# First chunks of batches 1 to 3 turned through memory, batch 0's loads in order of items, last weights split a step later

**Profiler page.** The page is one execution under the profiler, slowest core; times in us unless marked ns, Lnnn a source line. Parts: engine busy times, 40 slices in busy tenths (PEclk is TensorE's granted clock), DMA queues, the critical chain, the costliest instruction groups (busy, mean ns, idle before and its releaser), DMA issues.

```text
span 1413.9 us, 22191 instructions
## 1 busy us (share of the span) xinstructions
PE 1357.6 (96%) x8676; PEld 1213.1 (86%) x8676; DVE 816.2 (58%) x1493; ACT 529.6 (37%) x957; POOL 348.9 (25%) x280
## 2 busy tenths in 40 slices
PE   7688699999999999999999999999999999999998
PEld 6576599899888888988888898998888989899887
DVE  4674777764444568764534578775445555555443
ACT  3354344433444344343434334344423232222222
POOL 3242155522212154532212145441200000000000
PEclk9799899999999999999999999999999999999999
DMA  8647455554345375455355364554332133221200
GB/s 210 149 138 226 130 144 160 138 123 138 103 141 156 95 185 140 120 135 150 88 153 151 102 175 127 147 136 139 101 101 75 34 72 90 75 56 42 60 16 23
DMA packets 277715, 167.72 MB, mean 119 GB/s; under 512 B 189920, under 2 KB 246244, under 8 KB 277372
## 3 DMA queue, kind: packets, MB, share of 16 engines
q1 hardware_dynamic: 256780, 137.40, 37.7%
q10 hardware_dynamic: 20832, 28.91, 6.6%
HBM read 99.01 MB, written 67.24 MB: 118 GB/s over the span
## 4 chain that ended last, share of the span: by engine, by line
PE 88%; DVE 7%; issue 2%; DMA 2%; ACT 0%; SPq 0%; POOL 0%; DVEq 0%; POOLq 0%; ACTq 0%
PE all_bank L104 15%; PE all_bank L105 15%; PE all_bank L106 15%; PE all_bank L1263 12%; PE all_bank L1265 12%; PE all_bank L1264 12%; PE all_bank L1176 1%; PE all_bank L1175 1%; PE all_bank L1105 1%; PE all_bank L1279 1%; DVE all_bank L973 1%; DMA all_in<-in_x 1%; DVE all_chunks L997 1%; DMA pre_in<-in_x 1%; DVE all_turned_lo L984 1%
## 5 line engine op out<-in xcount | busy, mean ns | idle before, releaser
L1263 PE MATMUL all_bank<-all_w_parts,all_hidden_hi 128*128 128x256 f32 x1568 | 441.4, 282 | 0.0
L1264 PE MATMUL all_bank<-all_w_parts,all_hidden_lo 128*128 128x256 f32 x1568 | 440.3, 281 | 0.0
L1265 PE MATMUL all_bank<-all_w_parts,all_hidden_hi 128*128 128x256 f32 x1568 | 440.3, 281 | 0.0
L990 DVE SCALAR_TENSOR_TENSOR all_hidden_lo<-all_bank,all_hidden_hi 128x512 fp32r<-128x512 f32 (+1 forms) x400 | 269.8, 680 | 287.5 <-ACT all_hidden_hi L754 286.9
L754 ACT ACTIVATE all_hidden_hi<-all_bank 128x512 fp32r<-128x512 f32 (+1 forms) x400 | 236.0, 590 | 442.7 <-PE all_bank L106 438.8
L104 PE MATMUL all_bank<-all_turned_lo,all_w_parts 128*128 128x512 f32 (+1 forms) x800 | 314.9, 394 | 17.1 <-DVE all_turned_lo L984 15.6
L105 PE MATMUL all_bank<-all_turned_hi,all_w_parts 128*128 128x512 f32 (+1 forms) x800 | 313.5, 392 | 0.0
L106 PE MATMUL all_bank<-all_turned_hi,all_w_parts 128*128 128x512 f32 (+1 forms) x800 | 313.3, 392 | 0.0
L1263 PEld LDWEIGHTS all_bank<-all_w_parts,all_hidden_hi 128*128 128x128 f32 x1568 | 295.3, 188 | 2.9 <-issue 0.7
L1264 PEld LDWEIGHTS all_bank<-all_w_parts,all_hidden_lo 128*128 128x128 f32 x1568 | 295.6, 189 | 2.0
L1265 PEld LDWEIGHTS all_bank<-all_w_parts,all_hidden_hi 128*128 128x128 f32 x1568 | 295.4, 188 | 0.0
(11 more groups left out here) (118 smaller groups left out, 1416.3 us busy)
## 6 DMA issues: line engine op xcount, KB each, us to landing
all_chunks<-tokens_scr SPq DMA_DIRECT2D x24, 512.0 KB, 5.3
out_y<-all_chunks SPq DMA_DIRECT2D x24, 512.0 KB, 3.1
x_scr<-all_xn SPq DMA_DIRECT2D x23, 512.0 KB, 2.9
all_blocks<-x_scr SPq DMA_DIRECT2D x184, 64.0 KB, 2.7
u_scr<-all_chunks SPq DMA_DIRECT2D x19, 512.0 KB, 3.7
all_blocks<-u_scr SPq DMA_DIRECT2D x152, 64.0 KB, 2.8
all_in<-a_scr SPq DMA_DIRECT2D x42, 224.0 KB, 3.6
c_scr<-all_out ACTq DMA_DIRECT2D x42, 224.0 KB, 3.0
```

Source lines behind the costliest of these rows:

```text
L990: dve.scalar_tensor_tensor(hidden_lo[:, m, 0:w], ring[e % 4][:, 0:w], 0.0, hidden_hi[:, m, 0:w].bitcast(F32), ALU.max, ALU.subtract).then_ ...
L1263: pe.matmul(to, hidden_hi[:, m, token], lo, start=m == 0, stop=False)
L1264: pe.matmul(to, hidden_lo[:, m, token], hi, start=False, stop=False)
L1265: done = pe.matmul(to, hidden_hi[:, m, token], hi, start=False, stop=m == M - 1)
```

**Starting point.**

| what | value |
|---|---|
| time, median of 3 (range) | 1416.26 us (1415.05 to 1416.53) |
| the profiled execution: time, span | 1415.73 us, 1413.9 us |
| TensorE busy, instructions | 1357.6 us (96%), 8676 |
| VectorE, ScalarE, GpSimd busy | 58%, 37%, 25% |
| TensorE on the chain that ended last | 88% |
| mean granted TensorE clock | 0.984 |
| eight TensorE transposes of chunk 2, on the chain | 0.88 us |
| transposes of chunks on TensorE (L1240) | 40, in five chunks |
| batch 0's rows, on the chain: one item every | 1.60 us |
| one ScalarE copy of a 112x512 bank | 0.60 us |

**Reference program.**

```python
X = np.fft.rfft(x, axis=1)                           # a filter along the sequence
x = np.fft.irfft(X * (filt_r + 1j * filt_i)[None], n=3136, axis=1)
h = (x.transpose(0, 2, 1) @ U @ V).transpose(0, 2, 1)      # mixing of tokens, rank 32
u = x + h
x = u + np.maximum(u @ w1_a, 0) @ w2_a               # block a: 256 -> 1024 -> 256
mu, var = x.mean(-1, keepdims=True), x.var(-1, keepdims=True)
xn = (x - mu) / np.sqrt(var + 1e-6) * gain
out = x + np.maximum(xn @ w1_b, 0) @ w2_b            # block b: 256 -> 1024 -> 256
```

**Change tried.** Four things move.

- Chunks 6, 12 and 18 are mixed one place earlier (place 8) and are turned through memory: stored at place 10, loaded at place 13, transposed by VectorE at place 15. Chunk 2 still goes through TensorE.
- In batch 0's middle stage the loads of `a_w` 5 to 13 no longer stand behind V, the last filters, U and the copies; the last filters go out between them, V behind them.
- ScalarE rounds V in the rows loop (items 3 to 9) and no longer in the middle stage.
- The second late weight matrix is split at t = 1, places 4 to 7, and no longer at t = 0, places 12 to 15; TensorE waits for it ahead of block b's second product at t = 1. Chunk 2's tokens are loaded at place 8.

```diff
@@ -180,7 +180,12 @@
 
 
 def by_memory(x, c):
-    return c < CHUNKS - 2 if x == "x" else c > 0 and mixed_early(c)
+    return c < CHUNKS - 2 if x == "x" else c > 0 and c != 2
+
+
+def turned_at(c):
+
+    return 3 if mixed_late(c) and by_memory("u", c) else 1
 
 
 def stored_earlier(x, c):
@@ -469,17 +474,18 @@
                     load_f(1, n)
                 load_w(3)
                 load_w(4)
+                for i in range(A_W, PAIRS):
+                    load_w(i)
+                    if i < A_W + 4:
+                        load_f(2, i - A_W)
+                    if i == 9:
+                        sp.dma_start(w_turned, dft_4_turned).then_inc(u_loaded, 16)
+                        sp.dma_start(u_raw, U.rearrange("(p m) r -> p (m r)", m=H)).then_inc(u_loaded, 16)
+                    if i == 11:
+                        load_raw(1)
+                        sp.dma_start(copies[:], copies_in).then_inc(const_loaded, 16)
                 for k in range(4):
                     sp.dma_start(v_raw[k * RANK:(k + 1) * RANK], V).then_inc(v_loaded, 16)
-                for n in range(4):
-                    load_f(2, n)
-                sp.dma_start(w_turned, dft_4_turned).then_inc(u_loaded, 16)
-                sp.dma_start(u_raw, U.rearrange("(p m) r -> p (m r)", m=H)).then_inc(u_loaded, 16)
-                sp.dma_start(copies[:], copies_in).then_inc(const_loaded, 16)
-                for i in range(A_W, PAIRS):
-                    load_w(i)
-                    if i == 11:
-                        load_raw(1)
                 load_raw(0)
                 sp.dma_start(gains[:], gain.rearrange("(k p) -> p k", p=128), allow_slow_non_contiguous=True).then_inc(gains_loaded, 16)
                 sp.wait_ge(x_summed, PAIRS)
@@ -582,19 +588,21 @@
                     if t == 0 and p == 10:
                         load_late(1)
                     c = t + 1
-                    if mixed_early(c + 1) and p == 8:
-                        load_tokens(c + 1)
-                    if mixed_late(c) and p == 7:
+                    if mixed_late(c) and p == (8 if c == 2 else 6):
                         if c == 2:
                             sp.wait_ge(late_split, 2 * M)
                         else:
                             all_out_stored(use(0, c // PER_BATCH + 1, 0))
                         load_tokens(c)
+                    if mixed_early(c + 1) and p == 8:
+                        load_tokens(c + 1)
                     if t and p == 1 and by_memory("x", t - 1):
                         load_blocks("x", t - 1)
                     if mixed_early(c) and p == 2:
                         store_turn("u", c)
-                    if mixed_early(c) and p == 8:
+                    if mixed_late(c) and by_memory("u", c) and p == 10:
+                        store_turn("u", c)
+                    if c < CHUNKS and by_memory("u", c) and p == (8 if mixed_early(c) else 13):
                         load_blocks("u", c)
                     if by_memory("x", t) and p == PLACES - 1:
                         store_turn("x", t)
@@ -638,14 +646,14 @@
                             first = 4 * (2 * (i - 3) + u)
                             done = act.activation(turned[:, :, first:first + 4, :], c_bank(i - 3, u).rearrange("d (k c m) -> d k c m", k=KB, c=4), ACT.Copy)
                         done.then_inc(c_copied, 1)
-                    if 8 <= i < 9 + PER_BATCH:
-                        round_v(i - 8)
                 act.wait_ge(c_copied, PAIRS)
                 for i in range(2):
                     round_c(i)
                 for i in range(PAIRS):
                     if i + 2 < PAIRS:
                         round_c(i + 2)
+                    if 3 <= i < 4 + PER_BATCH:
+                        round_v(i - 3)
                     wait(act, a_out_stored[i % A_OUT], 16 * (i // A_OUT))
                     act.wait_ge(rows_summed, i + 1)
                     act.activation(a_out[i % A_OUT], bank[i % 2][:P, :], ACT.Copy).then_inc(rows_copied, 1)
@@ -778,7 +786,7 @@
                         round_hidden("b", t - 1, 2 * p + 1)
                     transform(g + 8 + p)
                 for i in range(4):
-                    if t + 1 < CHUNKS and i == 1:
+                    if t + 1 < CHUNKS and i == turned_at(t + 1):
                         round_turned("u", t + 1)
                     if t < CHUNKS and i == 1:
                         act.wait_ge(var_ready, t + 1)
@@ -1055,19 +1063,19 @@
                         rest_of_turned("x", t - 1)
                     if t < CHUNKS and i % 2 and i < tiles(t):
                         take_first(t, i // 2)
-                    if t == 0:
-                        split_late(0, 2 * i)
-                        split_late(0, 2 * i + 1)
+                    if t < 2:
+                        split_late(t, 2 * i)
+                        split_late(t, 2 * i + 1)
                     transform(g + 4 + i)
                 for p in range(4):
                     if t:
                         rest_of_hidden("b", t - 1, 2 * p)
                         rest_of_hidden("b", t - 1, 2 * p + 1)
-                    if mixed_late(t + 1) and p == 2:
+                    if mixed_late(t + 1) and p == (2 if t == 1 else 1):
                         mix(t + 1)
                     transform(g + 8 + p)
                 for i in range(4):
-                    if t + 1 < CHUNKS and i == 1:
+                    if t + 1 < CHUNKS and i == turned_at(t + 1):
                         rest_of_turned("u", t + 1)
                     if t < CHUNKS and i == 0:
                         variance(t)
@@ -1075,9 +1083,6 @@
                         take("b", t - 1, i // 2)
                     if t < CHUNKS and i == 2:
                         normalise(t)
-                    if t == 0:
-                        split_late(1, 2 * i)
-                        split_late(1, 2 * i + 1)
                     transform(g + 12 + i)
 
         @block.tensor
@@ -1308,12 +1313,12 @@
                         second("a", t, i)
                     transform(g + 4 + i)
                 if t == 1:
-                    pe.wait_ge(late_split, 2 * M)
+                    pe.wait_ge(late_split, M)
                 for p in range(4):
                     if t:
                         first("b", t - 1, 2 * p)
                         first("b", t - 1, 2 * p + 1)
-                    if mixed_late(t + 1) and p == 1:
+                    if mixed_late(t + 1) and p == (1 if t == 1 else 0):
                         if t + 1 != 2:
                             pe.wait_ge(t_split, 2 * ((t + 1) // PER_BATCH + 1))
                         mix(t + 1)
@@ -1321,6 +1326,8 @@
                 if t + 1 < CHUNKS and not by_memory("u", t + 1):
                     pe.wait_ge(pair_taken, SUM["mix", t + 1, tiles(t + 1) // 2 - 1] + 1)
                     turn("u", t + 1, tokens[(t + 1) % 4])
+                if t == 1:
+                    pe.wait_ge(late_split, 2 * M)
                 for i in range(4):
                     if t and i < tiles(t - 1):
                         second("b", t - 1, i)
```

**Effect.** Run time went down by 0.82%.

The kernel after took 1404.01 us (median; 1403.84 to 1404.65) beside 1415.8 us for the kernel before in the same comparison: a ratio of 0.9918, 95% interval 0.990 to 0.9935, so 11.8 us faster. Its profiled execution has a span of 1402.3 us against 1413.9 us.

What follows compares the result with a forecast made beforehand. TensorE, busy 96% of the span, was taken to set the time. Gains summed as 10.5 - 2 + 6.5 - 1.5 + 2.0 = 15.5 us, so 1400.7 us; predicted 1400.5 us, 1392 to 1408 eight times in ten.

Steps and rivals of the forecast that it cites:

- Loads in order of items: Batch 0's middle stage: with loads ahead of V, 10.5 us of TensorE's 12.2 us wait gained, less 2 us for rounding V.
- the rounding of V in the rows loop: ScalarE in the rows loop: a third 0.60 us copy, 1.8 against 1.60 us an item; 2 us added for seven items.
- Weights split a step later: Second late matrix, t = 0: TensorE's 9.7 us wait shrinks to 3 us, 6.5 us gained, less 1.5 us at t = 1.
- The cost of the moved splits: At t = 1 the splits crowd the turn of block b's input and delay chunk 2's tokens: 1.5 us back.
- Turns through memory: Chunks 6, 12, 18: 24 transposes off TensorE, 2.7 us gained, 0.7 us perhaps given back by the late turn at place 15.
- The feared other side: V before the first weight matrix delays splits for rows and block a some 14 us; turns 2 us late each: near 1421 us.
- the two long gaps: TensorE's waits of 12.2 us (middle stage) and 9.7 us (late matrix), said to be most of its first 180 us' waiting.

**Why the prediction was right in sum and wrong in one term.**

The main cause of the measured 11.8 us is the order of batch 0's loads: with that order and the later rounding of V alone, put into the kernel before, the kernel took 1401.44 us against 1414.32 us (ratio 0.9907, 0.9882 to 0.9931), by the medians more than the whole change. The turns through memory add about 2 us in the traces, and the later split takes some back: alone it made the kernel 4.8 us slower. The forecast of 15.5 us in sum came as near as it did because the first term was too small and the second had the wrong sign; that these two errors partly cancelled is luck.

- *Loads in order of items: 8.5 us forecast, about 13 measured.* The mechanism was right: in the kernel before, the middle stage's sixth matrix landed behind V and the filters, and TensorE stood 12.2 us; in the kernel after that wait is gone. The size of the idle time was right too: 10.5 us of the wait were counted, and TensorE's idle time in the stage fell by 10.7 (18.7 to 8.0 us). What the forecast left out is the clock: the stage's matmuls took 30.9 us in place of 33.3 (granted clock 0.81 between 28 and 50 us before, 1.00 after), so the stage became 13.1 us shorter (51.99 to 38.86 us). The 2 us for the rounding of V in the rows loop came out as 1.2 (the rows took 22.5 us in place of 21.3); seven items at 1.8 in place of 1.60 us, the working given, make 1.4.
- *Weights split a step later: 5 us gained in the forecast, 4.8 us lost when done alone.* This is the step that failed: "the turn could start near 154.2 us in place of 161.0 and 3 us of the wait stay: 6.5 us gained". The turn did start that much earlier, and 3.1 us of the wait did stay. But the rest of the wait was taken for time won without asking what else was ready when it ended. Batch 1's first frequency product, behind a store, a load and a split, was not: it kept TensorE waiting 5.0 us with the split moved alone (3.5 us in the kernel after), and another frequency product 2.9 us. With the split moved alone TensorE was idle for 16.2 us between chunk 0's transposes and t = 1 in place of 16.8, and its matmuls there took 79.6 us in place of 76.5, at a mean granted clock of 0.91 in place of 0.93. When batch 1's frequencies were put two places later, both waits shrank, and in the traces the late split saved 2.3 us up to chunk 6 where it had cost 3.6; by the times, beside their own runs of the kernel before, the move was worth 4.2 us with the late split (ratio 0.9918 to 0.9888) and 1 us with the early one (0.9901 to 0.9894), with overlapping intervals. So it was these two waits, with the clock, that took the gain; how much each took is open.
- *The cost of the moved splits, 1.5 us forecast,* was not measured by itself. The eight pairs of split instructions took 5.7 us on VectorE at t = 0 and 11.5 us at t = 1, by their rows, with GpSimd at work beside several of them; the 2.9 us wait is for a multiplication that stood on VectorE behind two of the pairs (178.57 to 181.75 us). With batch 1's frequencies two places later the pairs took 12.7 us and the late split gained all the same, so what counts is what stands behind them, not their length.
- *Turns through memory: 2.0 us forecast, 2.1 in the steps of the traces.* The time of this part alone (ratio 0.9995, 0.9982 to 1.0008) neither bears out nor excludes that size, but its own trace has the same three gains.
- The feared other side, V in front of the first weight matrix, did not come: the rows follow the middle stage after 6.6 us, 7.9 before, and block a began 13.6 us earlier (107.41 in place of 121.05 us).
- One reading at the start was off: the two long gaps, 21.9 us, are half of what TensorE waits in the first 180 us by the list of waits (44.3 us), not most of it. No term of the sum rests on that.

Of the 4.2 us that the kernel after lost between chunk 0's transposes and t = 1, only 0.5 had been lost when block a's second product began (18.96 us behind the transposes, 18.46 before). The clock was lower at the start of block a, where the first matmul took 0.77 us in the kernel after and 0.47 us before, and the first 12 matmuls ended 2.3 us later for it; but the kernel before then stood 1.5 us for a split that the kernel after found ready. What brought the clock down there was not isolated. The other 3.7 us came behind that point, up to the variance of chunk 1: the four kernels with the early split and the frequencies in place take 74.8 to 75.0 us for it, whatever their loads and turns, the later split alone 77.8 and the kernel after 78.6.

**What to carry to other kernels.**

A wait that ends last hides those that would have ended a little earlier: before its length is booked as a gain, find the next instruction of the waiting engine and what it needs, back to the store or load that its chain begins with. In a queue that issues in program order, a load that is needed soon is to stand ahead of the bulky one that is needed late; here that order, with the rounding of V moved behind it, was worth 13 us. When work is moved to another step, price it there, among the work of the engines that run beside it.

**What the runs showed of the hardware.**

VectorE's small splits from SBUF to SBUF take three to five times as long while GpSimd is at work (0.43 and 1.40 us, 0.28 and 1.30 us, below). Timeline of the kernel after, VectorE, then GpSimd:

```profile
168.62 0.30 DVE L971 CAST all_w_parts<-all_chunks 128x256 fp32r<-128x256 f32 x1
168.95 1.40 DVE L973 TENSOR_TENSOR all_w_parts<-all_chunks,all_w_parts 128x256 fp32r<-128x256 f32 x1
170.27 1.30 DVE L971 CAST all_w_parts<-all_chunks 128x256 fp32r<-128x256 f32 x1
...
172.92 0.68 DVE L1005 TENSOR_TENSOR all_chunks<-all_bank,all_chunks 128x512 f32<-128x512 f32 x1
...
174.31 0.28 DVE L971 CAST all_w_parts<-all_chunks 128x256 fp32r<-128x256 f32 x1
174.62 0.43 DVE L973 TENSOR_TENSOR all_w_parts<-all_chunks,all_w_parts 128x256 fp32r<-128x256 f32 x1
```

```profile
168.67 1.40 POOL L846 TENSOR_TENSOR all_direct<-all_direct,all_cross 120x512 f32<-120x512 f32 x1 [4.41 <-DVE all_cross L887]
170.03 1.40 POOL L857 TENSOR_TENSOR all_w_lo<-all_w,all_w_hi 120x464 fp32r<-120x464 f32 x1
171.38 1.35 POOL L860 TENSOR_TENSOR all_part_lo<-all_in,all_part_hi 112x512 fp32r<-112x512 f32 x1
172.68 1.48 POOL L866 TENSOR_TENSOR all_y_lo<-all_direct,all_y_hi 120x512 fp32r<-120x512 f32 x1
```

The same cast took 0.28 us with GpSimd idle and 1.30 us beside it, ending about when GpSimd's instruction did; the addition that reads one input from PSUM took 0.68 us beside GpSimd (172.92 us), and all 147 additions of this form in the kernel took 0.68 to 0.69 us.

The Trainium skill's page "SBUF — State Buffer", section "SBUF: two separate sides", says that VectorE and GpSimd share one pair of SBUF ports, that a VectorE instruction with two SBUF inputs, against a GpSimd instruction that reads SBUF, or a VectorE instruction in a mode that uses both ports, and the GpSimd instruction take it one after the other, each for its whole length, and that the loser is blocked. By that rule the trace agrees for the subtraction, 1.40 against 0.43 us, and for the addition from PSUM, which is not held up; the cast has one input, and its 1.30 us agree only if it runs in such a mode, which no run here shows.

Unlooked-for too was how much of a gain a lower clock can take: for the same 455 matmuls TensorE was busy for 76.51 us at a mean granted clock of 0.93 and 83.86 us at 0.86. The matmuls of block a took 0.63 us each behind the 2.9 us wait and 0.39 to 0.40 us ahead of it, at 1.2 in place of 2.4 GHz (granted clock 0.50 from 184.7 to 191.0 us, 1.00 from 178.8 to 181.7 us).
